# Attention steps on one core: the transposes of the probabilities move to the end of TensorE's step, and the score tiles alternate between two PSUM banks

## The diff under test

On TensorE the transposes of unit n-1 now stand last in the step, behind the turned output of unit n-3 and the values of unit n-2. The scores of unit 2 of a pair go to the second bank of `wide`, and unit 4's second half is made first, there; scores into a bank now wait for the maximum that last read this bank. On VectorE both maxima stand first in the step, then the copy of the turned probabilities, the sums, the normalising and the reciprocal. The splits of q and k for the next pair come one step earlier on ScalarE and VectorE. The order within ScalarE's step is otherwise as before.

```diff
-        def score_parts(K):
-            return ((0, 0, SPLIT), (512, SPLIT, S)) if K > 512 else ((0, 0, K),)
+        def score_parts(i):
+            if i == 4:
+                return (512, SPLIT, S), (0, 0, SPLIT)
+            return ((512 if i == 2 else 0, 0, KEYS[i]),)
...
 # ScalarE, step
+                if following is not None and n % NT == 0:
+                    q_high(*following)
                 if following is not None and n % NT == 1:
-                    q_high(*following)
-                if following is not None and n % NT == 2:
                     k_high(following[1])
...
 # VectorE, step
                 if n < PAIR_UNITS:
                     maximum(it, n, 0)
+                    maximum(it, n, 1)
+                if turn_u is not None:
+                    copy_probs(it, turn_u)
                 if sum_u is not None:
                     R, own = ROWS[unit(sum_u)[1]], it if sum_u >= 0 else it - 1
                     ve.tensor_scalar(sums_eps[sum_u % 2][0:R, :],
                                      sums[0:R, bass.ds(own * UNITS + 2 * (sum_u % PAIR_UNITS), 2)], TINY, None,
                                      ALU.add).then_inc(m["sums_eps_ready"], 1)
-                if n < PAIR_UNITS:
-                    maximum(it, n, 1)
-                if turn_u is not None:
-                    copy_probs(it, turn_u)
+                if out_u is not None:
+                    normalise(it, out_u)
                 if sum_u is not None:
                     dve.wait_ge(m["sums_eps_ready"], it * PAIR_UNITS + (sum_u + 1))
                     ve.reciprocal(inv[sum_u % 2][0:R, :], sums_eps[sum_u % 2][0:R, :]).then_inc(m["inv_ready"], 1)
-                if out_u is not None:
-                    normalise(it, out_u)
                 following = next_pair(it, n)
+                if following is not None and n % NT == 1:
+                    q_low(*following)
                 if following is not None and n % NT == 2:
-                    q_low(*following)
-                if following is not None and n % NT == 3:
                     k_low(*following)
...
 # TensorE, scores
-                if age(it, u, 1) is not None:
-                    pe.wait_ge(m["max_ready"], it * UNITS + 2 * u)
-                alone(pe)
-                for at, a0, a1 in score_parts(K):
+                for part, (at, a0, a1) in enumerate(score_parts(i)):
+                    lag = 2 if i in (2, 3) or (i == 4 and part == 0) else 1
+                    if age(it, u, lag) is not None:
+                        pe.wait_ge(m["max_ready"], it * UNITS + 2 * (u + 1 - lag))
+                    alone(pe)
...
 # TensorE, step
                 if n < PAIR_UNITS:
                     scores(it, n)
-                if turn_u is not None:
-                    turn_probs(it, turn_u)
                 if out_u is not None:
                     turn_out(it, out_u)
                 if values_u is not None:
                     values(it, values_u)
+                if turn_u is not None:
+                    turn_probs(it, turn_u)
```

More of the change, by code:

```diff
@@ L342, in moe_chain_kernel, with score_view @@
         PADS = 2 * (1 + NT)
-        def score_parts(K):
-            return ((0, 0, SPLIT), (512, SPLIT, S)) if K > 512 else ((0, 0, K),)
-        def score_view(hh, R, K):
-            if K > 512:
+        def score_parts(i):
+            if i == 4:
+                return (512, SPLIT, S), (0, 0, SPLIT)
+            return ((512 if i == 2 else 0, 0, KEYS[i]),)
+        def score_view(hh, i):
+            R, K = ROWS[i], KEYS[i]
+            if i == 4:
                 return wide[hh][0:R, :].rearrange("p (a k) -> p a k", a=2)[:, :, 0:SPLIT]
-            return wide[hh][0:R, 0:K]
+            at = score_parts(i)[0][0]
+            return wide[hh][0:R, at:at + K]
         def key_view(t, R, K):
@@ L947, in maximum @@
                 scored = key_view(bias[b], R, K)
-                ve.tensor_tensor_reduce(out=scored, in0=score_view(hh, R, K), in1=scored, scale=-1.0, scalar=3.0e38,
+                ve.tensor_tensor_reduce(out=scored, in0=score_view(hh, i), in1=scored, scale=-1.0, scalar=3.0e38,
                                         op0=ALU.add, op1=ALU.min,
@@ L1305, in scores @@
                                       start=(n == 0), stop=False, skip_group_check=True)
-                at, a0, a1 = score_parts(K)[-1]
+                at, a0, a1 = score_parts(i)[0]
                 d0 = at + (K - R) - a0
```

## The program it belongs to

```python
B, H, S, D = q.shape                       # 2, 8, 576, 64
scores = scale * np.matmul(q, k.transpose(0, 1, 3, 2))
cum = np.cumsum(np.maximum(s, 0.0), axis=-1)
bias = -(cum[:, :, :, None] - cum[:, :, None, :])
scores = np.where(causal, -1000000000.0, scores + np.minimum(bias, 0.0))
scores = scores - np.max(scores, axis=-1, keepdims=True)
attn = np.exp(scores)
attn = attn / (np.sum(attn, axis=-1, keepdims=True) + 1e-09)
return np.matmul(attn, v).astype(np.float32)
```

## Where the time went without the edit

| what | value |
|---|---|
| median of 3 runs | 698.1 us (697.92 to 700.87) |
| profiled execution, own time | 699.29 us |
| its span | 697.4 us |
| TensorE busy | 661.7 us (95%) |
| VectorE busy | 462.4 us (66%) |
| ScalarE busy | 304.4 us (44%) |
| GpSimd busy | 289.6 us (42%) |
| chain that ended last, TensorE's share | 88% |

### One profiled run, no edit

One profiled execution on the slowest core, in us unless ns is written; L12 is line 12 of the kernel. 1 busy time (PEld: TensorE's weight loads), 2 busy tenths in 40 slices (PEclk: granted clock), 3 DMA queues, 4 the chain that ended last, 5 costly groups with the idle time before them and its releaser, 6 DMA issues.

```text
span 697.4 us, 12709 instructions
## 1 busy us (share of the span) xinstructions
PE 661.7 (95%) x4576; PEld 597.5 (86%) x4577; DVE 462.4 (66%) x1091; ACT 304.4 (44%) x704; POOL 289.6 (42%) x273
## 2 busy tenths in 40 slices
PE   5889899869999999999999999999999999999996
PEld 5776777659999999999899889988998998899885
DVE  3688887646888888858665476556655665666463
ACT  2777777506767776735132233223312331333120
POOL 4777777443222122205422552354245324532515
PEclk9999999989999999999999999999999999999999
DMA  6624425337677777720001110110011001100003
GB/s 205 231 88 169 161 73 175 111 114 257 215 235 246 240 247 236 242 91 30 31 18 45 61 51 12 60 61 32 30 61 61 31 31 60 61 31 1 1 0 137
DMA packets 30090, 73.98 MB, mean 106 GB/s; under 512 B 5584, under 2 KB 5584, under 8 KB 30032
## 3 DMA queue, kind: packets, MB, share of 16 engines
q1 hardware_dynamic: 28128, 66.84, 29.3%
q0 software_dynamic: 1584, 5.15, 2.1%
q10 hardware_dynamic: 320, 1.22, 0.6%
HBM read 65.64 MB, written 7.55 MB: 105 GB/s over the span
## 4 chain that ended last, share of the span: by engine, by line
PE 88%; issue 3%; DVE 3%; POOL 2%; DMA 1%; ACT 1%; SPq 0%; DVEq 0%; POOLq 0%; ACTq 0%
PE wide L1566 26%; PE bank L1536 16%; PE bank L1415 7%; PE wide L1536 6%; PE wide L1429 6%; PE bank L1352 4%; PE wide L1304 4%; PE bank L1336 3%; PE bank L1417 3%; PE wide L1431 3%; PE bank L1490 2%; PE bank L1319 2%; PE wide L1490 1%; PE bank L1279 1%; PE wide L1309 1%
## 5 line engine op out<-in xcount | busy, mean ns | idle before, releaser
L1257 DVE SCALAR_TENSOR_TENSOR acc<-wide,p,acc 128x512 f32<-128x512 f32 x135 | 101.4, 751 | 72.6 <-PE wide L1566 72.6
L567 POOL TENSOR_TENSOR bias<-cum_bc,cum_col 64x64 f32<-64x64 f32 (+4 forms) x80 | 57.7, 730 | 32.3 <-ACT probs L708 27.3
L636 POOL TENSOR_TENSOR wr1l<-stages,wr1h 128x1024 fp32r<-128x1024 f32 x8 | 19.2, 2401 | 103.3 <-ACT wr1h L785 103.3
L636 POOL TENSOR_TENSOR wr0l<-stages,wr0h 128x1024 fp32r<-128x1024 f32 x7 | 16.8, 2400 | 101.2 <-ACT wr0h L785 101.2
L948 DVE CUSTOM_DVE_ANT_0 bias<-wide,bias 64x64 f32<-64x64 f32 (+4 forms) x80 | 38.6, 484 | 29.7 <-PE wide L1309 22.1
L1566 PE MATMUL wide<-wr0h,hT0l 128*128 128x512 f32 x144 | 56.1, 389 | 0.0
L1566 PE MATMUL wide<-wr1h,hT1h 128*128 128x512 f32 x144 | 56.1, 389 | 0.0
L1566 PE MATMUL wide<-wr1h,hT1l 128*128 128x512 f32 x144 | 56.1, 389 | 0.0
L1566 PE MATMUL wide<-wr0h,hT0h 128*128 128x512 f32 x144 | 56.1, 389 | 0.0
L1566 PE MATMUL wide<-wr0l,hT0h 128*128 128x512 f32 x144 | 56.0, 389 | 0.0
L1566 PE MATMUL wide<-wr1l,hT1h 128*128 128x512 f32 x144 | 56.0, 389 | 0.0
(11 more groups left out here) (304 smaller groups left out, 2146.8 us busy)
## 6 DMA issues: line engine op xcount, KB each, us to landing
stages<-in_moe_w SPq DMA_DIRECT2D x96, 512.0 KB, 4.3
cum_bc<-cum_dram SPq DMA_DIRECT2D x6, 576.0 KB, 7.9
x_rows<-x_slots SPq DMA_DIRECT2D x7, 384.0 KB, 4.6
v_nat<-in_v SPq DMA_DIRECT2D x8, 320.0 KB, 3.1
q_raw<-in_q SPq DMA_DIRECT2D x8, 288.0 KB, 3.0
k_raw<-in_k SPq DMA_DIRECT2D x8, 288.0 KB, 3.7
cum_bc<-cum_dram ACTq DMA_DIRECT2D x2, 576.0 KB, 5.1
x_dram<-x_nat SPq DMA_DIRECT2D x1, 1024.0 KB, 5.8
```

The source lines that it names most:

```text
L567: g.tensor_tensor(bias[u % BIASES][0:R, 0:K], cum_bc[0:R, bass.ds((4 * odd + 2 * pl + hh) * S, K)], cum_col[0:R, i, bass.ds(it * 4 + (2 * ...
L636: g.tensor_tensor(wr[r % 2][1][:, W2AT:ROUND_W], stage[slot], wr[r % 2][0][:, W2AT:ROUND_W].bitcast(F32), ALU.subtract).then_inc(m["w2_lo" ...
L1257: ins = ve.scalar_tensor_tensor(out=acc[:, t, :], in0=y, scalar=p_, in1=acc[:, t, :], op0=ALU.mult, op1=ALU.add)
```

## Expected

The prediction took TensorE and ScalarE taking turns to bound the changed attention: about 20.6 us a pair against 15.1, 5.5 more, eight pairs 44 us, less 2 for pipeline ends, 42 us more: 740 us, range 727 to 750.

## Timing with the edit

Change in run time: +7.9%.

The changed kernel took 753.85 us (median of 4, 751.59 to 756.70) against 698.62 us for the kernel before (4 runs, 697.92 to 700.87): a ratio of 1.0787, 95% interval 1.0738 to 1.0835. It is slower, as forecast, but by 55 us where 42 were forecast, and lies above the range's upper end of 750 us.

What follows compares the result with a forecast made beforehand.

Steps and rivals of the forecast that it cites:

- the direction: Whole kernel: slower by over 0.5%, chance 0.93; within 0.5% 0.02, faster by over 0.5% 0.05.
- the circle: Attention: TensorE and ScalarE take turns, only scores still overlap; about 20.6 us a pair of heads, 5.5 us more than 15.1.
- The length of the circle at full clock: Attention, per pair: ScalarE 11.6 us, turned outputs 2.3, values 4.3, transposes 2.1, handovers 1.0; sum 21.3, taken as about 20.6.
- half of the transposes: TensorE's transposes of turned probabilities: only head 0's count, since ScalarE's copy needs only those; 2.1 us a pair.
- five handovers: Between TensorE and ScalarE in the attention: five of about 0.2 us each, 1.0 us a pair.
- some overlap: Busy times in the attention hold some pipeline overlap, so 21.3 us a pair was taken as about 20.6.
- The waits before the scores: TensorE's scores wait for the previous unit's maxima; the change removes these waits, worth at most 1.5 us a pair.
- The strongest way to the other side: Attention: TensorE doesn't wait for ScalarE's output copy, score waits go, 12 us, for 686 us; faster by over 0.5%: 0.05.

## Looking back

### Why the direction and the circle were right, and the size was not

- **The main cause.** TensorE's new order closed a circle. ScalarE's copy of the turned probabilities waits for the transposes, which now end TensorE's step; behind that copy stand two exponentials and the splits, and only then the output copy that TensorE's next turned output waits for; values and transposes stand behind it on TensorE. With TensorE's order alone changed the kernel took 751.7 us, against 753.85 us for the whole change and 698.6 us before. With the whole change but the output copy moved ahead of the exponentials it took 706.3 us. Of the 55 us the circle by itself gives 42 to 43 us, and a lower granted clock of TensorE, which came with its waits, the other 12.4 us.
- **ScalarE keeps its program order.** In the changed kernel's chain of waits the output copy starts at 75.24 us, right behind 1.61 us of exponentials, though TensorE had finished the output that it copies by 72.6 us. The Trainium skill says as much in "PSUM — Partial Sum Buffer", section "Engine vs sequencer instructions": the queues of ScalarE, VectorE and GpSimd are strictly first in, first out. The trace agrees: the copy could have run from 72.6 us on, and for the first 0.5 us of that ScalarE did nothing but wait for the transposes, until 73.13 us. TensorE's turned outputs waited 17.6 us in all for output copies between 50 and 130 us.
- **The length of the circle at full clock was right.** The forecast added ScalarE's work, turned outputs, values, half of the transposes and five handovers, less some overlap, to 20.6 us a pair. With spare matmuls in TensorE's idle time, which held the clock at 1.00, a pair took 20.6 us (123.5 us for six) and the kernel 741.4 us, 42.3 us above the kernel before; forecast were 42. With TensorE's order alone changed, one pair stayed at 1.00 without spare matmuls and took 20.66 us. Read off the chain of waits of one pair of 20.69 us, the terms are 10.9 us for ScalarE (forecast 11.6), 2.4 for the turned outputs (2.3), 3.9 for the values (4.3), 2.5 for the transposes that ScalarE waits for (2.1) and 0.9 for handovers (1.0). They add up to 20.7 us, where the forecast had 21.3 less 0.7 for overlap: the right terms, none of them off by more than 0.7 us. That the total came within 0.1 us is in part luck, since terms were off in both directions. Taking the values out of the circle, with TensorE's transposes ahead of them, gave 16.3 to 16.4 us a pair, where the forecast's sum less 4.3 gives 16.3 and the measured terms 16.8.
- **The step that failed: TensorE's clock had no term.** The forecast took every TensorE duration from a stretch with a granted clock of 1.00 and kept it for a kernel in which TensorE would idle a third of the time. The granted clock fell: 0.70 to 0.92 in the six middle pairs, with stretches at 0.50, the lower of the two levels (1.2 and 2.4 GHz). The values of a pair went from 4.28 to 6.86 us at 0.70, the turned outputs from 2.31 to 3.27 us. The missing term measures 753.85 - 741.44 = 12.4 us, the change against the same kernel with spare matmuls that held the clock at 1.00, and is all but 1.5 us of the miss of 13.9 us. In the profiled executions 10.2 us of it lie in the six middle pairs (133.7 against 123.5 us). Windows of 2 us of the changed kernel, around one fall:

```profile
50.00:52.00 2.00, 0.73 (x11) 0.41 (x9) 1.49 (x8) 2.00 (x6) 0.51 (x1) 1.00 0.00 0
...
56.00:58.00 2.00, 0.47 (x4) 0.35 (x4) 1.75 (x9) 1.39 (x5) 1.38 (x2) 1.00 0.00 0
58.00:60.00 2.00, 2.00 (x25) 1.67 (x25) 0.00 (x0) 0.00 (x0) 0.00 (x0) 0.67 0.04 8
60.00:62.00 2.00, 1.34 (x10) 0.75 (x7) 1.80 (x9) 1.96 (x7) 1.07 (x1) 0.50 0.58 169
...
64.00:66.00 2.00, 2.00 (x10) 1.29 (x9) 0.89 (x6) 1.52 (x6) 1.31 (x3) 0.50 1.04 346
66.00:68.00 2.00, 2.00 (x14) 1.35 (x12) 2.00 (x5) 0.06 (x1) 2.00 (x3) 0.50 0.99 362
68.00:70.00 2.00, 2.00 (x20) 1.60 (x18) 0.97 (x4) 0.88 (x2) 1.72 (x2) 0.77 0.87 265
```

- Ahead of the fall TensorE, the first busy column, worked 0.47 us of 2; within the next 2 us the clock fell to 0.50, and it rose again behind stretches in which TensorE was busy throughout. The Trainium skill, "TensorE: Matmul & The Clock Gate", section "What's actually happening", has the clock follow how busy TensorE has been of late, in two levels. The trace agrees as far as the levels and the order of events go. It doesn't show which wait brings a fall: behind 50 to 52 us, with 0.73 us of work in 2, the clock stayed at 1.00, and with TensorE's order alone changed one whole pair ran at 1.00 between neighbours at 0.85 and 0.92, though its waits for output copies were no shorter than those of the pair ahead of it (6.2 against 5.0 us in all). In a circle a fall bites twice: the clock falls in a stretch with waits, and the slower matmuls lie on the path that the waits made.
- **The waits before the scores.** The forecast put them at most at 1.5 us a pair, 12 us in all. Without TensorE's new order the rest of the change took 690.1 us, 9.6 us less, and a pair fell from 15.1 to 13.7 us. The forecast put these waits down to the maximum of the unit before, which the rows that it read don't show: they name no releaser. The two score banks, which loosen just that wait, gave 2.5 us by themselves, VectorE's new order 2.9 us, both 3.5 us, and the full 9.6 us came only with the earlier splits of q and k. The gain was real, but in the changed kernel nobody sees it: TensorE waits for the output copy, and the whole change (753.85 us) is no faster than its order alone (751.7 us).
- **The strongest way to the other side** assumed that TensorE doesn't wait for the output copy. It does, 17.6 us between 50 and 130 us; 686 us would have needed the circle to stay open.
- **What stays open.** With the output copy moved early a pair still took 15.8 to 16.2 us, in the mean 15.9, 0.8 us more than before. Its trace shows a new wait: the values waited 3.2 us between 50 and 130 us for VectorE's normalising, which stands behind VectorE's copy of the turned probabilities and so behind the moved transposes as well, and no values waited for it before. That this second partner makes up the 0.8 us wasn't tested. What the earlier splits of q and k give by themselves, 5 to 6 us beside the banks and VectorE's order, wasn't run.

### What to carry to other kernels

Before an engine's work is moved in a software pipeline, follow each in-order partner's own step list from the instruction that waits for the moved work to the next one that the first engine waits for: here a single small copy at the head of ScalarE's next step made two engines take turns that had worked side by side, and moving that copy took back 47.6 of 55 us. When such a circle closes, add the durations along it, and give TensorE's clock a term of its own if the circle leaves TensorE idle: durations measured at full clock missed 12.4 of 55 us here. Spare matmuls that fit the idle time show what the clock costs. A reorder that has good parts and a bad one should be timed in parts: with TensorE's order left alone the same change made the kernel 1.3% faster.

### What the runs showed of the hardware

- TensorE's granted clock fell to 0.50 in a kernel in which no matmul of the turned outputs waited longer than 2.0 us: it fell among many short waits, with no long one among them. With TensorE's order alone changed, pairs with such waits ran at granted clocks from 0.84 to 1.00. In the kernel with the values behind the transposes, which does the same work in 16.3 us a pair, it stood at 1.00 in the same part.
- Work that nobody needs made a kernel faster: 64 spare bf16 matmuls a pair (18, 18, 20, 4 and 4) took 12.4 us off, and 60 that were spread evenly took 5.6 us off, and with these the turned output began 0.59 us behind the output copy in one step, where the handover took 0.14 us without them: they started behind a wait for VectorE and outlasted the idle time.
